# Mask rows of the first head pair copied inside SBUF, and similarity matmuls split and spread between transposes, in a clustered-attention kernel

## The diff under test

SIM becomes two halves, SA and SB (six matmuls each), which alternate with the four transposes of the next chunk; BACK of a chunk moves one chunk later, behind the next chunk's first transpose or first half. `simT` and `eq` get two buffers. The two OH transposes move from ahead of the last SIM to between its halves. ScalarE copies the mask rows of the first pair from its SBUF tile `ohT` straight to `Q2` and `K2`; the store to DRAM stays for the later pairs. BACK of the last chunk goes to `back[1]`, so that the second score tile waits for the copies out of `front` instead of for the last EQ.

```diff
-            eq = sb("eq", [P, 2, SIMS], where=prep)
...
-            simT = [x[:, n, 0:GW] for n in range(2)]
+            simT = [[x[:, i, GW * n:GW * (n + 1)] for n in range(2)] for i in range(2)]
+            eq = [x[:, 2 + i, 0:2 * SIMS].rearrange("p (n y) -> p n y", n=2) for i in range(2)]
...
-        pairs_T = [[("T", i, 0), ("T", i, 1)] for i in range(NPAIR)]
-        first_T = [("T", 0, 0), ("T", 1, 0), ("T", 0, 1), ("T", 1, 1)]
-        oh_steps = [("OH", 0, 0), ("OH", 0, 1)]
-        pe_steps = first_T[0:1] + [("CENT", 0, 0)] + first_T[1:]
+        pairs_T = [[("T", i, 0), ("T", i + 1, 0), ("T", i, 1), ("T", i + 1, 1)] for i in range(0, NPAIR, 2)]
+        sims = [[("SA", i, 0), ("SB", i, 0), ("SA", i, 1), ("SB", i, 1)] for i in range(LAST + 1)]
+        pe_steps = pairs_T[0][0:1] + [("CENT", 0, 0)] + pairs_T[0][1:]
         for i in range(LAST):
-            q_next, k_next = pairs_T[2 * i + 3]
-            pe_steps += pairs_T[2 * i + 2] + [("SIM", i, 0), q_next, ("SIM", i, 1), k_next, ("BACK", i, 0)]
-        pe_steps += oh_steps + [("SIM", LAST, 0), ("SIM", LAST, 1), ("BACK", LAST, 0)]
+            following = list(pairs_T[i + 1])
+            pe_steps += following[0:1] + ([("BACK", i - 1, 0)] if i > 0 else []) + sims[i][0:1]
+            for n in range(1, 4):
+                pe_steps += [following[n], sims[i][n]]
+        pe_steps += [sims[LAST][0], ("BACK", LAST - 1, 0), sims[LAST][1], ("OH", 0, 0), sims[LAST][2], ("OH", 0, 1),
+                     sims[LAST][3], ("BACK", LAST, 0)]
...
+        def sim_back(i):
+
+            return front[:, 2 * BANK * (i % 2):2 * BANK * (i % 2) + 2 * BANK] if i < LAST else back[1][:, :]
...
-            dve_steps += [("BEST", i, 0), ("EQ", i, 0)] + low[0:2] + [("FIRST", i, 0)] + low[2:4]
+            dve_steps += [low[0], ("BEST", i, 0), ("EQ", i, 0), low[1], low[2], ("FIRST", i, 0), low[3]]
...
-            sp.wait_ge(oh_stored[0], 32)
-            head_onehots(0, 0)
-            head_onehots(0, 1)
...
                     act.wait_ge(oh_copied, u + 1)
+                    for j in range(2):
+                        act.dma_start((Q2, K2)[u][j][D:D + C, :].bitcast(F32),
+                                      ohT[u][j * C:(j + 1) * C, :]).then_inc(head_in[j], 16)
                     act.dma_start(onehot_dram[u, 0:P, :], ohT[u]).then_inc(oh_stored[0], 16)
...
             scores(0, 0)
-            pe.wait_ge(oh_eq, LAST + 1)
+            pe.wait_ge(sim_copied, 2 * (LAST + 1))
             scores(0, 1)
...
                             pe.wait_ge(oh_copied, 2)
+                        if first_pair and n == 1:
+                            pe.wait_ge(oh_eq, LAST + 1)
```

More of the change, by code:

```diff
@@ L210, in attention @@
         LAST = NPAIR // 2 - 1
-        pairs_T = [[("T", i, 0), ("T", i, 1)] for i in range(NPAIR)]
-        first_T = [("T", 0, 0), ("T", 1, 0), ("T", 0, 1), ("T", 1, 1)]
-        oh_steps = [("OH", 0, 0), ("OH", 0, 1)]
-        pe_steps = first_T[0:1] + [("CENT", 0, 0)] + first_T[1:]
+        pairs_T = [[("T", i, 0), ("T", i + 1, 0), ("T", i, 1), ("T", i + 1, 1)] for i in range(0, NPAIR, 2)]
+        sims = [[("SA", i, 0), ("SB", i, 0), ("SA", i, 1), ("SB", i, 1)] for i in range(LAST + 1)]
+        pe_steps = pairs_T[0][0:1] + [("CENT", 0, 0)] + pairs_T[0][1:]
         for i in range(LAST):
-            q_next, k_next = pairs_T[2 * i + 3]
-            pe_steps += pairs_T[2 * i + 2] + [("SIM", i, 0), q_next, ("SIM", i, 1), k_next, ("BACK", i, 0)]
-        pe_steps += oh_steps + [("SIM", LAST, 0), ("SIM", LAST, 1), ("BACK", LAST, 0)]
-        T_order = [step for step in pe_steps if step[0] == "T"]
+            following = list(pairs_T[i + 1])
[4 more added lines that the diff above has]
+                     sims[LAST][3], ("BACK", LAST, 0)]
+        T_order = [step for pair in pairs_T for step in pair]
         T_place = {step: n + 1 for n, step in enumerate(T_order)}
         in_front = ("T", 0, 1)
-        back_steps = [step for step in pe_steps if step[0] in ("T", "OH") and step != in_front]
-        place = {step: back[n % 2] for n, step in enumerate(back_steps)}
+        back_T = [step for step in T_order if step != in_front]
+        place = {step: back[(n + 1) % 2] for n, step in enumerate(back_T)}
         place[in_front] = front[:, 2 * BANK:4 * BANK]
+        place["OH", 0, 0] = place["OH", 0, 1] = back[0]
         def sim_place(i, u):
@@ L238, in attention @@
         OH_COPIES = 2 + OH_PIECES
-        def s_pair(i):
-            at = 2 * BANK * (i % 2)
-            return front[:, at:at + 2 * BANK]
         def grouped(a):
@@ L320, in onehot_made @@
                 b, half = ch // 2, ch % 2
-                own = grouped(eq[:, :, :])
+                own = grouped(eq[ch % 2])
                 pool.wait_ge(oh_eq, ch + 1)
@@ L330, in onehot_made @@
                     onehot[b][:, :, half * (H * C // 2):(half + 1) * (H * C // 2)].rearrange("p m (g c) -> p m g c", c=C),
-                    eq[:, :, :].rearrange("p n (t g c) -> p (n t) g c", t=NT, c=C),
+                    eq[ch % 2].rearrange("p n (t g c) -> p (n t) g c", t=NT, c=C),
                     first[:, :, :].rearrange("p n (t g) -> p (n t) g", t=NT).unsqueeze(3).broadcast_to(shape),
@@ L439, in _ @@
                                          scale=SCALE if u == 0 else 1.0).then_inc(prep_hi, 1)
-                elif kind == "SIM":
+                elif kind == "SB":
                     act.wait_ge(sim_mm, 2 * i + u + 1)
-                    wait(act, sim_tr, i)
-                    nc.scalar.activation(simT[u], sim_place(i, u),
+                    wait(act, sim_tr, i - 1)
+                    nc.scalar.activation(simT[i % 2][u], sim_place(i, u),
                                          ACT.Copy).then_inc(sim_copied, 1)
@@ L456, in onehot_piece @@
                     act.wait_ge(oh_stored[0], 32)
+                    for j in range(2):
+                        act.wait_ge(head_in[j], HEAD_LOADS)
                 mask_rows(u, ohT[u][:, half * GW:(half + 1) * GW], av_bank)
@@ L527, in sims_of @@
             def sims_of(ch):
-                return grouped(s_pair(ch).rearrange("p (n x) -> p n x", n=2)[:, :, 0:SIMS])
+                return grouped(sim_back(ch).rearrange("p (n x) -> p n x", n=2)[:, :, 0:SIMS])
             def first_link(ch):
                 dve.wait_ge(oh_prio, ch + 1)
-                nc.vector.tensor_reduce(first[:, :, :], grouped(eq[:, :, :]), AX.X, ALU.max).then_inc(oh_first, 1)
+                wait(dve, oh_made, ch)
+                nc.vector.tensor_reduce(first[:, :, :], grouped(eq[ch % 2]), AX.X, ALU.max).then_inc(oh_first, 1)
             for kind, i, u in dve_steps:
@@ L549, in _ @@
                     dve.wait_ge(oh_best, i + 1)
-                    wait(dve, oh_made, i)
-                    nc.vector.tensor_tensor(grouped(eq[:, :, :]), sims_of(i), spread(best[:, :, :]),
+                    wait(dve, oh_made, i - 1)
+                    nc.vector.tensor_tensor(grouped(eq[i % 2]), sims_of(i), spread(best[:, :, :]),
                                             ALU.is_equal).then_inc(oh_eq, 1)
@@ L621, in _ @@
                     continue
[L622 to L629, removed]
+                if kind in ("SA", "SB"):
+                    if kind == "SA":
+                        pe.wait_ge(prep_lo, T_place["T", 2 * i + 1, u])
+                        if u == 0:
+                            if i == 0:
+                                pe.wait_ge(c_ready, 5)
+                            wait(pe, oh_eq, i - 1)
+                    for n in (0, 1) if kind == "SA" else (2, 3):
                         g, cols = 2 * i + n // 2, slice(GW * (n % 2), GW * (n % 2) + GW)
@@ L633, in _ @@
                                                     start=(n == 0 and m == 0), stop=(n == 3 and m == 2))
-                    last.then_inc(sim_mm, 1)
+                    if kind == "SB":
+                        last.then_inc(sim_mm, 1)
                     continue
                 if kind == "BACK":
+                    if i == LAST:
+                        pe.wait_ge(prep_lo, T_place["T", NPAIR - 1, 1])
                     for n in range(2):
@@ L640, in _ @@
                         for m in range(HT):
-                            last = nc.tensor.transpose(sim_place(i, n)[:, m * P:(m + 1) * P],
-                                                       simT[n][:, m * P:(m + 1) * P], ident[:, :])
+                            at = BANK * n + m * P
+                            last = nc.tensor.transpose(sim_back(i)[:, at:at + P],
+                                                       simT[i % 2][n][:, m * P:(m + 1) * P], ident[:, :])
                     last.then_inc(sim_tr, 1)
@@ L646, in _ @@
                 out = place[kind, i, u]
[L647 to L652, removed]
+                if kind == "OH":
+                    pe.wait_ge(prep_lo, T_place["T", NPAIR - 2, 1])
+                    wait(pe, oh_copied, u)
+                elif (kind, i, u) in back_T[2:]:
```

(1 more changed line is left out.)

## The computation

```python
# B, H, S, D = 2, 8, 768, 64; 16 clusters of each head
q_assign = np.argmax(np.einsum('bhsd,hcd->bhsc', q_n, c_n), axis=-1)   # q_n, k_n, c_n: unit length
k_assign = np.argmax(np.einsum('bhsd,hcd->bhsc', k_n, c_n), axis=-1)
mask = q_assign[:, :, :, None] == k_assign[:, :, None, :]
scores = scale * np.matmul(q, k.transpose(0, 1, 3, 2))
scores = np.where(mask, scores, -1000000000.0)
scores = scores - np.max(scores, axis=-1, keepdims=True)
attn = np.exp(scores)
attn = attn / (np.sum(attn, axis=-1, keepdims=True) + 1e-09)
out = np.matmul(attn, v)      # then x + mixers, twice
```

## Baseline

| what | value |
|---|---|
| median of 3 runs | 796.19 us (795.12 to 796.47) |
| the profiled execution: its own time | 797.05 us |
| the profiled execution: span | 794.9 us |
| TensorE busy, of the span | 769.0 us (97%) |
| VectorE busy | 448.6 us (56%) |
| ScalarE busy | 360.1 us (45%) |
| GpSimd busy | 136.2 us (17%) |
| mean granted TensorE clock | 0.991 of full speed |

### Its profile

How to read it: one execution, slowest core, us unless ns; L and a number is a source line. 1 busy time by engine, 2 the same in 40 slices (tenths; PEclk the granted TensorE clock), 3 DMA queues, 4 the chain that set the end, 5 groups by cost and what they waited for, 6 DMA issues and landing times.

```text
span 794.9 us, 12871 instructions
## 1 busy us (share of the span) xinstructions
PE 769.0 (97%) x3985; PEld 660.1 (83%) x3985; DVE 448.6 (56%) x761; ACT 360.1 (45%) x740; POOL 136.2 (17%) x162
## 2 busy tenths in 40 slices
PE   6978999999999889999999999999999999999998
PEld 5867999999999668888888888888888888888886
DVE  4758999999999684332633343324254335334333
ACT  5537888888888634232332322323113333323321
POOL 1341322332237760000300030000300000000000
PEclk9979999999999999999999999999999999999999
DMA  8614445353532123323233324333003333332334
GB/s 293 178 62 136 111 106 126 97 124 98 127 96 64 42 104 106 99 87 104 80 106 95 89 80 123 88 106 92 15 1 106 86 99 84 102 105 82 102 105 172
DMA packets 82712, 81.08 MB, mean 102 GB/s; under 512 B 7296, under 2 KB 68864, under 8 KB 82688
## 3 DMA queue, kind: packets, MB, share of 16 engines
q1 hardware_dynamic: 82112, 79.20, 35.3%
q10 hardware_dynamic: 576, 1.57, 0.5%
HBM read 57.15 MB, written 4.72 MB: 78 GB/s over the span
## 4 chain that ended last, share of the span: by engine, by line
PE 63%; DVE 2%; ACT 0%; issue 0%
PE bank L946 29%; PE bank L955 29%; PE bank L933 2%; PE bank L914 2%; PE bank L897 1%; DVE kT_hi L1056 1%; DVE x L1074 0%; DVE x L1107 0%; DVE w_lo L1046 0%; DVE t L1065 0%; ACT qT_hi L1005 0%; DVE uT_lo L1051 0%
## 5 line engine op out<-in xcount | busy, mean ns | idle before, releaser
L1083 DVE SCALAR_TENSOR_TENSOR h_lo<-bank,h_hi 128x512 fp32r<-128x512 f32 x84 | 58.1, 692 | 259.7 <-ACT h_hi L1024 259.7
L1024 ACT ACTIVATE h_hi<-bank 128x512 fp32r<-128x512 f32 x84 | 50.4, 601 | 299.3 <-PE bank L946 299.3
L955 PE MATMUL bank<-w_hi,h_hi 128*128 128x512 f32 x336 | 131.2, 390 | 0.0
L946 PE MATMUL bank<-uT_hi,w_hi 128*128 128x512 f32 x336 | 131.2, 390 | 0.0
L955 PE MATMUL bank<-w_hi,h_lo 128*128 128x512 f32 x336 | 130.8, 389 | 0.0
L946 PE MATMUL bank<-uT_hi,w_lo 128*128 128x512 f32 x336 | 130.8, 389 | 0.0
L946 PE MATMUL bank<-uT_lo,w_hi 128*128 128x512 f32 x336 | 130.8, 389 | 0.0
L955 PE MATMUL bank<-w_lo,h_hi 128*128 128x512 f32 x336 | 130.7, 389 | 0.0
L566 DVE TENSOR_TENSOR pT_lo<-back,pT_hi 128x384 fp32r<-128x384 f32 x192 | 98.1, 552 | 8.6 <-ACT pT_hi L470 5.2
L470 ACT ACTIVATE pT_hi<-back 128x384 fp32r<-128x384 f32 x192 | 84.7, 498 | 38.5 <-PE back L697 35.7
L559 DVE TENSOR_REDUCE negmax<-front 128x1 f32<-128x768 f32 x96 | 91.4, 952 | 11.8 <-PE front L612 11.8
(11 more groups left out here) (119 smaller groups left out, 1047.7 us busy)
## 6 DMA issues: line engine op xcount, KB each, us to landing
w_raw<-in_moe_w_ch_dram SPq DMA_DIRECT2D x168, 256.0 KB, 2.8
Q<-qT_hi SPq DMA_DIRECT2D x64, 96.0 KB, 2.1
K<-kT_hi SPq DMA_DIRECT2D x64, 96.0 KB, 2.1
q_raw<-in_q_dram SPq DMA_DIRECT2D x8, 384.0 KB, 6.7
k_raw<-in_k_dram SPq DMA_DIRECT2D x8, 384.0 KB, 6.5
Q<-qT_lo SPq DMA_DIRECT2D x32, 96.0 KB, 2.1
K<-kT_lo SPq DMA_DIRECT2D x32, 96.0 KB, 2.1
v_raw<-in_v_dram SPq DMA_DIRECT2D x16, 192.0 KB, 2.6
```

The costliest lines, as they stand in the source:

```text
L946: last = nc.tensor.matmul(hid[par][:, :], w[par][:, kd, :], y[cc % 2][:, kd, :], start=(kd == 0 and m == 0), stop=(kd == KD - 1 and m == 2))
L955: last = nc.tensor.matmul(acc[k][:, :], y[par][:, k * P:(k + 1) * P], w[par][:, :], start=(start and m == 0), stop=(stop and m == 2))
L1024: nc.scalar.activation(h_hi[par][:, :], hid[par][:, :], ACT.Relu).then_inc(h_hi_made, 1)
L1083: nc.vector.scalar_tensor_tensor(out=h_lo[par][:, :], in0=hid[par][:, :], scalar=0.0, in1=h_hi[par][:, :].bitcast(F32), op0=ALU.max, op1=A ...
```

## Measured

The kernel needs nearly the same time, 0.48% less.

| | before | after |
|---|---|---|
| median, 20 runs each | 797.33 us (795.12 to 800.38) | 793.10 us (790.03 to 795.96) |
| ratio | 1 | 0.9952, 95% interval 0.994 to 0.9964 |
| profiled execution: span | 794.9 us | 792.0 us |
| mean granted TensorE clock of it | 0.991 | 0.994 |

The ratio is 3.8 us less (the plain difference of the medians is 4.2 us): faster, by less than the 5.0 us that were forecast, and inside the range. Runs of one kernel lie up to 6 us apart, so the traces have to say where the time went.

A forecast was written before the change was run, and what follows sets the result against it. TensorE was taken as busy nearly all the time from the first scores on, so an earlier start counts in full. Preparation and exit 4.5 us plus clock 0.5 made 5.0, to 791.2 us, 8 in 10 between 788.8 and 793.9.

The forecast's parts named there:

- An earlier start of the attention: From first scores to the end TensorE is busy nearly all the time, so an earlier start moves the end equally.
- Preparation: Ahead of the attention, transposes' waits for VectorE mostly vanish: about 0.6 us in each of three chunks, 1.5 us counted.
- Exit: Between preparation and first scores, the copy inside SBUF drops the reload, 3.2 us, and perhaps some of the store's 5.1 us.
- The last EQ: Row maximum, begun at 49.14 us, can't run before the last EQ, ended at 45.69: a bound of 3.45 us.
- Clock: From 40 to 60 us, granted clock 0.74 after the idle stretch; a shorter idle may avoid this, 0.5 us counted.
- The limit of 1.5 us: From 40 to 60 us, avoiding the low clock is worth 1.5 us at most, as ScalarE and VectorE share the pace.
- The way to a slower time: VectorE and ScalarE's DMA issues pace the preparation, last BACK slips 4 us or more, end near 798 us; slower 0.04.

The follow-up runs named there:

- one fill: The whole change, with 26 transposes of the identity added on TensorE in its idle stretch ahead of the last BACK: 791.67 us, ratio 0.9929.

## Review

### Why the prediction was right in the sum and wrong in its terms

The main cause is the denser preparation: with the new order alone, and the mask rows still going through DRAM, the kernel was already 3.3 us faster (0.9959), of 3.8 us for the whole change (0.9952). The copy inside SBUF added about half a microsecond on top of it, which is within the noise.

In the traces, with the clock up at about the same time, the last similarity matmul starts 3.0 us earlier (42.23 to 39.23 us with the new order alone; 2.5 us in a pair of executions with a late clock). From there to the first scores, the stretch called the exit here, it takes 1.3 us less (5.25 to 3.99 us, whole change). From the first scores to a fixed later transpose 0.4 us are lost again (13.69 to 14.10 us). The sum, 3.9 us, is an estimate put together from three traces; it agrees with the measured 3.8.

- An earlier start of the attention moves the end by as much: right in the main, but a pair of traces shows it only roughly. With the whole change the first scores came 2.5 us earlier and the span was 2.9 us shorter, but the execution before also had 3.4 us at half of TensorE's granted clock near 276 us, and the one after had none. With the order alone they came 3.3 us earlier and the span was 2.0 us shorter, with 3.4 us more at half clock in all.
- Preparation, 1.5 us by filling the holes where transposes wait for VectorE: the mechanism was right and the size too small. A chunk (two head pairs) went from 8.3 to 7.50 us, 0.8 us and not the 0.6 of its hole, three times, and the hole of 0.87 us at the start, which the count left out, went too. Where the other 0.2 us of a chunk come from is not shown.
- Exit, 3.0 us of the 4.5 by dropping the reload of the mask rows from DRAM: this is the term that was mis-sized. It was worth 1.3 us, since ScalarE's DMA issues took the place of the reload. The prediction named the six DMA issues on ScalarE and put no price on them. ScalarE stood still for 2.08 us ahead of its second mask copy (1.1 us of it after the transposes were done) and for 1.92 us ahead of its last product copy, and TensorE idled 3.02 us ahead of the last back-transpose. With all six issues moved to SyncE the back-transpose waited 0.25 us, and the exit took 2.32 us.
- A second cost shows when the stores are moved to another engine. With ScalarE issuing the copies, stores issued at once by SyncE gave first scores 4.95 us after the last similarity matmul, and stores held until the copies had landed 2.68 us; the copies of the K rows landed after 2.8 to 4.2 us in the one and 2.0 to 2.2 us in the other. In the whole change they landed after 2.0 to 2.2 us, so it paid the issues and not this. The copies on SyncE with the stores left beside them gained nothing that could be measured (0.9944 for 0.9952); copies first and then stores, all on SyncE, gave 0.9915.
- The last EQ (the comparison with the best cluster on VectorE) as a bound at 45.69 us for the first row maximum: wrong, since it hangs on the same product copy. It ended at 47.20, and the row maximum started there.
- The parts don't add: the copy alone in the old order gave 2.8 us (0.9965), the order alone 3.3, together 3.8. About 0.9 us of the copy's 2.8 goes with a higher mean granted clock in its runs (0.9937 for 0.9918 before), an estimate. The old order has its second mask transposes 4.8 us ahead of the preparation's last similarity matmul, and most of the issues hide there; the new order moves them to 1.6 us ahead, where they are exposed.
- The price of the way through DRAM was itself partly something else: moving only the loads of U and V behind the reload, in the kernel before, made the store land in 3.2 us instead of 5.1 and the kernel 2.0 us faster (0.9975).
- Clock, 0.5 us by a shorter idle: none. The idle stretch went from 3.78 to 3.02 us and the time at half clock between 40 and 62 us stayed 10.2 us. The limit of 1.5 us, set because ScalarE and VectorE share the pace there, doesn't fit the traces: from the first scores to the fixed later transpose it took 10.8 to 11.8 us in four without half clock and 13.6 to 14.1 in five with 10.2 us of it. But these are different kernels, and filling TensorE's idle stretches, which kept the clock up, left the median at 0.9943. So its worth isn't shown.
- The way to a slower time, ScalarE's issues and VectorE setting the pace, was half real. The issues did delay the last back-transpose, by 2.8 us (it waited 3.02 us, and 0.25 us with the issues on SyncE), but VectorE's operations fitted into 7.50 us a chunk.
- The total was partly luck: 1.5, 3.0 and 0.5 us were forecast and about 3.0, 0.9 (1.3 less the 0.4 lost after the first scores) and nothing came, so the errors went both ways and left a sum inside the range.

### What to carry to other kernels

When a transfer is taken off the critical path, price the issues of what replaces it on the engine that makes them, and look for what that engine does next for someone else. Send what is waited for first, and bulk that nobody waits for (here the stores, and the loads of U and V) behind it. With all issues off ScalarE, the stores behind the copies and TensorE kept busy at the start, the ratio went from 0.9952 to 0.9901; the loads of U and V weren't moved in that kernel. Two changes that shorten the same stretch have to be tried one at a time, since the first can use up the slack that hid the second's cost. And before the spans of two traces are compared, look for half clock anywhere in them: here 3.4 us of it came and went hundreds of microseconds behind the change.

### What the runs showed of the hardware

- Two issues of 48 KB copies inside SBUF took 1.16 us of ScalarE, and 2.17 us while SyncE was issuing and transferring the 384 KB stores. One issue of such a store took 0.34 to 0.40 us where no copy was ahead of it on its engine, and 0.60 to 1.44 us behind two copies on ScalarE.
- When the first transposes become fast is not set by the kernel: it was near 9 to 10.5 us in some executions and past 11.7 us in others, with the same first transposes, and moved the end of the preparation by 1.2 to 1.9 us. The granted clock reads 1.00 there, so only their durations show it (1.5 us for six, then 0.82). The Trainium skill says in "TensorE: Matmul & The Clock Gate", section "What's actually happening", that the number of matmuls at low clock at a kernel's start varies from run to run. The traces agree: between two and five groups of six transposes ran at half clock. With 15 transposes of the identity ahead of them it was one.
- In the exit the half clock (1.2 of 2.4 GHz) lasted 10.2, 6.8, 3.4 or 0 us. The length of a wait of TensorE doesn't tell which: 3.02 us was followed by 10.2 us of it in the whole change, 3.03 us by 6.8 us with the start transposes. A wait of 2.52 us for the first exponential lowered the clock with one fill, and one of 2.46 us left it up with the stores after landing; a wait of 1.44 us left it up in one kernel and lowered it in another. Near 270 us a wait of 2.2 us lowered it in the execution of before and not in that of the whole change.
